# SBUF addresses, the summing and storing of a finished token block, and who splits two outputs, in an attention and mixture-of-experts kernel

### Which function is being tuned?

```python
scores = np.where(mask, scale * np.matmul(q, k.transpose(0, 1, 3, 2)), -1e9)
attn = softmax(scores)                       # written out in the reference
x = np.matmul(attn, v).transpose(0, 2, 1, 3).reshape(2304, 512)
p = domain_probs / (domain_probs.sum(-1, keepdims=True) + 1e-09)
for e in range(4):                           # w1[e]: 512 x 1024, w2[e]: 1024 x 512
    h = np.maximum(x @ w1[e], 0.0)
    out += p[:, e:e + 1] * (h @ w2[e])
```

### What does the change do?

Three things are changed. SBUF tensors start at multiples of 128 bytes instead of 64. `x_lo` of pairs 14 and 15 is made by VectorE at the end of steps 3 and 5 of the first token block, not by GpSimd right after the attention. The store of a finished block is issued in two halves, at steps 4 and 6 of the next block instead of both at step 1; and where the next block is the last (plain) one, the seven `combine` operations are three in step 0 (as before) and one in each of steps 1 to 4, after `h_lo`, where before the fourth stood at the end of step 0 and three stood in step 1 ahead of `hidden(s, 1)`. Between the Strassen blocks the `combine` operations stay where they were.

```diff
-            size = (4 * int(np.prod(shape[1:])) + 63) // 64 * 64
+            size = (4 * int(np.prod(shape[1:])) + 127) // 128 * 128
-        top = (nc.sbuf_base + 63) // 64 * 64
+        top = (nc.sbuf_base + 127) // 128 * 128
+        STORE_AT = (4, 6)
+        LATE_SPLIT = (3, 5)
...
-                if i == 1 and b > 0:
-                    store_block(b - 1)
-            store_block(BLOCKS - 1)
+                if i in STORE_AT and b > 0:
+                    store_half(b - 1, STORE_AT.index(i))
+            for k in range(2):
+                store_half(BLOCKS - 1, k)
...
-            for p in (PAIRS - 2, PAIRS - 1):
-                x_lo_of(p)
...
+            def x_lo_of(p):
+                dve.wait_ge(x_hi_out, p + 1)
+
+                dve.wait_ge(x_ready, p)
+                nc.vector.tensor_tensor(x_lo[:, x_cols(p)], x_sum[:, p % 2, :], x_hi[:, x_cols(p)].bitcast(F32),
+                                        ALU.subtract).then_inc(x_ready, 1)
...
                         if first_outs:
                             combine(b - 1, range(FIRST_OUTS))
-                        if last_outs:
-                            combine(b - 1, range(FIRST_OUTS + 1, OUTS))
                         hidden(s, 1)
                         w2_lo_of(s)
                     h_lo_of(s, 1)
                     if s < STAGES:
                         sums_lo_of(s)
+                        if i in LATE_SPLIT:
+                            x_lo_of(PAIRS - len(LATE_SPLIT) + LATE_SPLIT.index(i))
+                    elif 0 < i <= OUTS - FIRST_OUTS:
+                        combine(b - 1, (FIRST_OUTS + i - 1,))
...
-                if first_outs:
-                    combine(b - 1, (FIRST_OUTS,))
+                    if first_outs:
+                        combine(b - 1, (FIRST_OUTS,))
```

More of the change, by code:

```diff
@@ L373, in store, with store_half @@
                 sp.dma_start(out_d[:, t:t + rows, :], total[:, n * rows:(n + 1) * rows, :]).then_inc(out_written, 16)
-            def store_block(b):
+            def store_half(b, k):
                 if b in (0, BLOCKS - 1):
                     rows = token_blocks[b][1] // (2 * P)
-                    for n in range(2):
-                        sp.wait_ge(plain_out, (0 if b == 0 else UNIT // P) + rows * (n + 1))
-                        store(b, n)
-                else:
-                    for n, done in ((1, READ_BY[5] - 1), (0, OUTS)):
-                        sp.wait_ge(p_out, OUTS * (b - 1) + done)
-                        store(b, n)
+                    sp.wait_ge(plain_out, (0 if b == 0 else UNIT // P) + rows * (k + 1))
+                    store(b, k)
+                else:
+                    n, done = ((1, READ_BY[5] - 1), (0, OUTS))[k]
+                    sp.wait_ge(p_out, OUTS * (b - 1) + done)
+                    store(b, n)
             sp.dma_start(qk_raw[0][:, 0:QW], qk[0, :, 0:QW]).then_inc(q_loaded, 16)
```

### Where does the old version spend its time?

How to read it: one execution, slowest core, us unless ns; L and a number is a source line. 1 busy time by engine, 2 the same in 40 slices (tenths; PEclk the granted TensorE clock), 3 DMA queues, 4 the chain that set the end, 5 groups by cost and what they waited for, 6 DMA issues and landing times.

```text
span 993.4 us, 15749 instructions
## 1 busy us (share of the span) xinstructions
PE 972.4 (98%) x6054; PEld 846.5 (85%) x6054; DVE 716.1 (72%) x1179; ACT 492.7 (50%) x929; POOL 168.1 (17%) x210
## 2 busy tenths in 40 slices
PE   8999999989999999999999999999999999998997
PEld 6888888878888888998998988988988988996886
DVE  6999999886766675666666866666677667675664
ACT  7999999843334334334334434333434434433443
POOL 8788888710000000000000000000000000000000
PEclk9999999999999999999999999999999999999999
DMA  4343224056555558756656766656676656655553
GB/s 107 95 132 86 78 78 142 15 174 207 191 196 207 170 191 276 254 174 208 211 176 207 250 219 201 221 173 203 215 238 195 216 183 200 211 163 177 181 176 122
DMA packets 71003, 176.75 MB, mean 178 GB/s; under 512 B 27024, under 2 KB 27536, under 8 KB 70928
## 3 DMA queue, kind: packets, MB, share of 16 engines
q1 hardware_dynamic: 70928, 175.73, 55.2%
HBM read 154.18 MB, written 21.53 MB: 177 GB/s over the span
## 4 chain that ended last, share of the span: by engine, by line
PE 80%; ACT 7%; DVE 6%; issue 4%; DMA 2%; POOL 0%; SPq 0%; DVEq 0%; ACTq 0%
PE banks L1036 39%; PE banks L1176 24%; PE banks L1141 12%; ACT probs L546 4%; ACT x_moved L557 2%; PE banks L996 2%; DVE pT_lo L714 2%; ACT pT_hi L552 2%; DMA w_raw<-w 2%; PE banks L1017 1%; DVE neg_max L694 1%; DVE x_sum L732 1%; PE banks L977 1%; DVE x_sum L724 1%; DVE w_lo L750 0%
## 5 line engine op out<-in xcount | busy, mean ns | idle before, releaser
L593 ACT CAST h_hi<-h_sum 128x512 fp32r<-128x512 f32 (+2 forms) x208 | 132.6, 637 | 311.9 <-DVE h_sum L793 212.1
L1036 PE MATMUL banks<-x_lo,w_hi 128*128 128x512 f32 (+1 forms) x640 | 240.9, 376 | 6.9 <-DVE h_sum L793 6.9
L1036 PE MATMUL banks<-x_hi,w_hi 128*128 128x512 f32 (+1 forms) x640 | 238.7, 373 | 0.0
L1036 PE MATMUL banks<-x_hi,w_lo 128*128 128x512 f32 (+1 forms) x640 | 238.4, 373 | 0.0
L793 DVE SCALAR_TENSOR_TENSOR h_sum<-banks,gate 128x512 f32<-128x512 f32 (+1 forms) x160 | 102.0, 637 | 174.7 <-PE banks L1036 174.5
L1176 PE MATMUL banks<-w_hi,h_lo 128*128 128x256 f32 (+1 forms) x672 | 193.0, 287 | 0.0
L1176 PE MATMUL banks<-w_lo,h_hi 128*128 128x256 f32 x672 | 190.3, 283 | 0.0
L1176 PE MATMUL banks<-w_hi,h_hi 128*128 128x256 f32 x672 | 190.2, 283 | 0.0
L824 DVE TENSOR_TENSOR h_lo<-h_sum,h_hi 128x512 fp32r<-128x512 f32 (+2 forms) x208 | 140.6, 714 | 38.7 <-ACT h_hi L593 33.8
L1036 PEld LDWEIGHTS banks<-x_lo,w_hi 128*128 128x128 f32 x640 | 121.3, 190 | 29.8 <-DVE w_lo L738 4.6
L1036 PEld LDWEIGHTS banks<-x_hi,w_hi 128*128 128x128 f32 x640 | 120.9, 189 | 22.6
(11 more groups left out here) (92 smaller groups left out, 1358.9 us busy)
## 6 DMA issues: line engine op xcount, KB each, us to landing
w_raw<-w SPq DMA_DIRECT2D x160, 512.0 KB, 3.8
w_hi<-sums_d SPq DMA_DIRECT2D x48, 512.0 KB, 5.6
w_lo<-sums_d SPq DMA_DIRECT2D x48, 512.0 KB, 6.5
qk_raw<-qk SPq DMA_DIRECT2D x15, 608.0 KB, 3.9
sums_d<-w_hi SPq DMA_DIRECT2D x16, 512.0 KB, 4.3
sums_d<-w_lo SPq DMA_DIRECT2D x16, 512.0 KB, 5.2
v_raw<-v SPq DMA_DIRECT2D x32, 160.0 KB, 2.9
gate<-gates_d SPq DMA_DIRECT2D x16, 256.0 KB, 6.5
```

The source lines that it names most:

```text
L593: nc.scalar.copy(h_hi[r][:, first:end, 0:half], h_sum[r][:, first:end, 0:half]).then_inc(h_hi_done, 1)
L1036: last = nc.tensor.matmul(banks[:, up_bank(s, g), 0:size], a[r][:, g, c * P:(c + 1) * P], b[:, x], start=c == 0 and i == 0, stop=c == KC - ...
```

### How long did it take before?

| what | value |
|---|---|
| median of three runs | 997.34 us (994.81 to 998.98) |
| profiled execution, its span | 995.19 us, 993.4 us |
| busy PE, DVE, ACT, POOL | 972.4, 716.1, 492.7, 168.1 us |
| PE busy in 240:400, 400:560, 560:720, 720:880 | 160.00 us in each |
| PE waits on line 1036 for `h_sum` in 870:994 | 4.8 us, two waits, the longest 3.4 |
| ACT waits for `w_raw` by DMA in `w1_hi_of` (line 566), after 220 us | 104.8 us over 76 copies |
| `combine` (line 845), 128x512 | 0.68 us each; in the last block three end by 891.37, one at 893.09, and three run from 897.23 to 899.33 |
| `hidden` after those last three | starts at 899.25 us |
| next long DVE wait | 5.05 us before `h_lo` at 906.99, for ACT's `h_hi` |
| DVE `w_lo` 128x1024 (line 738), 128x512 `h_lo` (line 824), means after 220 us | 1.218 us, 0.689 us |
| DMA share in 896:900, 900:906, 906:912 | 0.32, 0.93, 0.44 |

### Faster or slower?

Run time went down by 1.6%.

The changed kernel takes 981.17 us (median of 4 runs, 980.68 to 981.64) where the kernel before takes 997.53 us (median of 4). The ratio is 0.9839, with a 95% interval of 0.9817 to 0.9861: 16.4 us faster, more than twice the 7.0 us forecast and outside the range.

What follows compares the result with a forecast made beforehand. The prediction took TensorE to bound the kernel, busy without a gap from 240 to 880 us; 5.6 us (last block) + 1.8 (turn) - 0.4 (late load) = 7.0 us gained, so 990.3 us, range 986.5 to 995.0.

Steps and rivals of the forecast that it cites:

- the addresses: SBUF tensors' new start addresses: counted as zero, since no row priced them.
- the last block: Last token block: TensorE's waits for a bank and late weights, plus clock loss, should go: 5.6 us, before 0.4 off.
- the turn: Between the stages: without GpSimd's two `x_lo` beside two VectorE operations, TensorE's wait of 1.8 us should go.
- a late load: 0.4 us taken off, since each stored half still shares the queues with the weights of its step.
- the wait behind the sums: Last block, step 1: three sums ahead of `hidden` make TensorE lose 1.34 us waiting for that bank; should go.
- the low clock behind the 3 us gap: Last block: clock at 0.87 and 0.95 of full speed for 24 us after the gap, counted as 1.2 us.
- the 3 us gap: Last block: SyncE, waiting for all seven sums before storing, issues weights late; TensorE loses 3.03 us; should go.
- VectorE's two `x_lo` in steps 3 and 5: First token block: the moved splits cost nothing, as VectorE has idle time and they are not needed before the fourth block.
- The way to no gain: Last block, steps 4 and 6: each half store delays weights, 3.03 us wait and clock loss come twice; about 998.4 us.

### Why was the prediction wrong, and where it was right?

The main cause of the miss: the addresses. The prediction took the new start addresses of the SBUF tensors as worth nothing, since no row priced them, and held that TensorE could gain nothing between 240 and 880 us because it was busy without a gap and its instructions did not change. That step failed; about half of the 16.4 us gained came from the addresses. With the addresses alone changed the kernel took 987.5 us against 995.26 (ratio 0.9923, 0.9897 to 0.9950), and 46 steps in the middle, in which TensorE has no gap, took 486.06 us instead of 491.40, the granted clock being 1.00 in both. One hole of 64 bytes in front of the weight tiles, which brings the weights w1 and w2 and the hidden tiles h from odd multiples of 64 to multiples of 128, gave the same 486.05 us and 987.71 us. What changes is how soon one matmul of 512 columns follows another: in the first token block 226.7 ns instead of 230.4 and 231.2, in the middle 229.1 instead of 233.4. It is not traffic of the other engines at that moment: once such a run has settled, the middle has 233.3 ns before and 226.6 to 226.7 ns after, whether VectorE and ScalarE are both idle or both busy. A busy share of 100% said that no other engine held TensorE up; it did not say that each matmul ran at its best. The rows before had no price for an address, as the prediction said; but the starts of the 512-column matmuls with w1 in the first token block already lay some 226 to 237 ns apart in that trace, a sign that time could be won there.

The schedule was sized well: forecast at 7.0 us (5.6 in the last block, 1.8 at the turn, less 0.4 for a late load), measured at 7.5 us by the ratio (0.9925, 0.9904 to 0.9946) with the old addresses put back.

- The turn, forecast 1.8 us: right. VectorE's `h_lo` and `w_lo`, which took 1.92 and 2.45 us beside GpSimd's `x_lo`, took 0.69 and 1.22 without it, and the kernel with the schedule alone was 2.15 us ahead by step 2, before any other part of the schedule could act.
- The last block, forecast 5.2 us net: right in mechanism. From step 64 to step 79 the kernel with the schedule alone was 5.9 us shorter than the kernel before, and the whole change 4.4 us. Moving only the stores took away TensorE's 3.4 us wait: SyncE issued the weights 2.6 us earlier, as it no longer stood in the store's wait, and they were ready 3.6 us after that instead of 5.8 us, with no stores just ahead of them. It left the wait behind the sums, 1.2 us. That run gained 5.2 us by the ratio (0.9948, 0.9929 to 0.9968), and 4.3 us between the two profiled executions.
- The 1.2 us that the prediction counted for the low clock behind the 3 us gap are not sure to follow it: with the addresses alone changed TensorE stood for 3.4 us at the same place in the profiled run, and the granted clock stayed at 1.00 from 896 to 930 us.
- VectorE's two `x_lo` in steps 3 and 5 cost nothing: with the schedule alone its steps 2 to 16 took 154.96 us, as in the kernel before.
- The way to no gain, each half store delaying the weights anew, did not come: with the whole change SyncE issued each half in about 0.44 us, and TensorE waited no more for `hidden` in the last block.

The two parts add: 0.9923 by 0.9925 is 0.9849, and the whole change measured 0.9839.

Two things stay open. Why the address counts at all was not found. And the rule is not simply that all operands should start at multiples of 128 bytes: with w1 and h at multiples of 128 and w2 at odd multiples of 64, the 256-column products of the middle ran at 118.0 ns against 119.6 with everything at multiples of 128, and the 46 steps took 483.13 us, while the 512-column products of h and w2 in the first block stayed slow at 232.1 ns. That kernel took 988.07 us, no better than the others within the noise.

### What carries over to other kernels?

On an engine that is busy without a gap, compare the distance between starts of equal instructions as well as the gaps: some 2% more on every long matmul cost 8 us here, and one hole of 64 bytes gave it back. Where tiles are placed by hand, try the stationary and moving tiles at multiples of 128 bytes, and measure, since the best placing differed between 512- and 256-column products. And a queue that waits in order should not hold a store whose data comes late in front of loads that are needed soon.

### What did the runs show of the hardware?

Two things were not expected. First, the pace of back-to-back fp32r matmuls, each with its own weight load, depended on the addresses of its operands, at the same granted clock: 226.7 ns for 512 columns in the first token block with all operands at multiples of 128 bytes, and 230.4 and 231.2 ns with w1, w2 and h at odd multiples of 64. The Trainium skill, page "SBUF — State Buffer", section "Operand start alignment", asks only for a multiple of the element size and says that its runs timed nothing. These runs do show a difference in time between two legal placings. The Trainium skill, page "TensorE: Matmul & The Clock Gate", section "Wait — 56ns, not 53.3ns?", gives 215.7 ns from start to start for 512 columns back to back. The traces here do not reach it: the means for 512 columns lie between 226.7 and 233.4 ns.

Second, the pace of a product is not set by its own operands alone. In the middle blocks the same w1 products, with w1 at odd multiples of 64, ran at a steady 233 ns behind products whose h and w2 were at odd multiples, and at 229 ns behind products whose h and w2 were at multiples of 128. In the first token block, behind 512-column products with h and w2 at odd multiples, they settled at 229 ns. With all operands at multiples of 128, a run after the 256-column products needed five slower matmuls (228 to 236 ns) before it settled at 227. That the products before are the cause is the reading that is left once the other engines' work is seen to make no difference (233.3 ns with VectorE and ScalarE idle or busy); no run tested it by itself.
